# Transposed attention outputs, a Horner rational on VectorE from PSUM, its denominator on GpSimd

### What does this kernel compute?

```python
# B, H, S, D = 4, 8, 768, 48
for t in range(S):
    state = alpha[:, :, t, :, None] * state + np.einsum('bhd,bhe->bhde', k[:, :, t], v[:, :, t])
    y[:, :, t] = np.einsum('bhd,bhde->bhe', q[:, :, t], state)
x = y.transpose(0, 2, 1, 3).reshape(B * S, H * D)          # 3072 x 384
h = x @ w_in                                                # 384 -> 2048
h2, h3 = h * h, h * h * h
P = a[0] + a[1] * h + a[2] * h2 + a[3] * h3
Q = 1.0 + np.abs(b[0]) * np.abs(h) + np.abs(b[1]) * h2
x = (P / (Q + 1e-06)) @ w_out                               # 2048 -> 384
h = x @ w_in2
sp = np.where(h > 20.0, h, np.log1p(np.exp(np.minimum(h, 20.0))))
out = (h * np.tanh(sp)) @ w_out2
```

### What does the change do?

- The attention outputs are made with features on partitions (`Y4`), so the copy and the transposes of y go. ScalarE and VectorE split them into `XA`, and six DMAs per step lay `XA` out in the tiles `X`; the rows of `w_in` are permuted on the host to match. The first layer waits for these DMAs (`x_laid`).
- The state enters the output product directly from `DC`; the block-diagonal copy `DP` goes. The new state is made before the step's output.
- Per block, ScalarE makes |h|, then |b1||h| + |b0|, and -(a3 h + a2). GpSimd multiplies the first two into the denominator's variable part. VectorE goes on with (t + ...) times h twice, reading h from PSUM, and the last Horner step lies in the quotient. The passes `denominator`, `cubic` and the old `numerator` over pairs go.
- The bank of hidden values comes free at `p_made` (VectorE) instead of `h_taken` (ScalarE).

```diff
+            for n in range(BLOCKS):                       # GpSimd
+                t1, t2, _, _ = work(n, 1)
+                e.wait_ge(S["h_k"], n + 1)
...
+                e.tensor_tensor(t2, t2, t1, ALU.mult).then_inc(S["q_made"], 1)
...
+            def lay_x(c):                                 # SyncE
+                e.wait_ge(S["x_low"], c + 1)
+                for to, of in x_place(c):
+                    e.dma_start(to.bitcast(F32), of.bitcast(F32)).then_inc(S["x_laid"], 16)
...
             def y_begin(c):                               # TensorE
-                for a in range(PAIRS):
-                    m = e.matmul(Y[:, a * 2 * DH:(a + 1) * 2 * DH], QK[0:ROWS, c % 2, a, :],
-                                 DP[0:ROWS, a, :], start=a == 0, stop=False)
+                for j in range(PAIRS):
+                    for i, p in HALVES:
+                        m = e.matmul(Y4[p:p + DH, j, :], DC[p:p + DH, j, :], QK[p:p + DH, c % 2, j, :],
+                                     start=j == 0, stop=False)
...
             def y_end(c):
-                for h in range(HEADS):
-                    m = e.matmul(Y[:, h * DH:(h + 1) * DH], SM[:, h % 2, h // 2, :],
-                                 V[:, c % VB, h * DH:(h + 1) * DH],
-                                 start=not carries(c) and h == 0, stop=h == HEADS - 1)
+                for j in range(PAIRS):
+                    for i, p in HALVES:
+                        m = e.matmul(Y4[p:p + DH, j, :], V[:, c % VB, (2 * j + i) * DH:(2 * j + i + 1) * DH],
+                                     SM[:, i, j, :], start=not carries(c) and j == 0, stop=j == PAIRS - 1)
...
-            def transpose_y(c):
-                e.wait_ge(S["y_copied"], c + 1)
-                for j in range(KT):
-                    m = e.transpose(Y[:, j * STEP:(j + 1) * STEP], YN[:, j * P:(j + 1) * P], IDENT[:, :])
-                m.then_inc(S["y_turned"], 1)
...
             def block_in(n):
-                    e.wait_ge(S["x_low"], (i + 1) * SPT)
+                    e.wait_ge(S["x_laid"], 96 * (i + 1) * SPT)
                     if n >= 2:
-                        e.wait_ge(S["h_taken"], n - 1)
+                        e.wait_ge(S["p_made"], n - 1)
...
             def rational(n):                              # ScalarE
-                e.activation(t1, h, ACT.Square).then_inc(S["h_squared"], 1)
-                e.activation(t2, h, ACT.Abs, scale=CF[:, 4:5]).then_inc(S["h_abs"], 1)
+                e.activation(t1, h, ACT.Abs).then_inc(S["h_abs"], 1)
+                e.activation(t2, t1, ACT.Identity, scale=ABS_B1, bias=ABS_B0).then_inc(S["h_k"], 1)
                 e.activation(t3, h, ACT.Identity, scale=NEG_A[3], bias=NEG_A[2]).then_inc(S["h_u"], 1)
-                e.activation(t4, h, ACT.Identity, scale=NEG_A[1], bias=NEG_A[0]).then_inc(S["h_taken"], 1)
...
-            def denominator(n):                           # VectorE
-                e.scalar_tensor_tensor(t2, t1, ABS_B1, t2, ALU.mult, ALU.add).then_inc(S["q_made"], 1)
-            def cubic(n):
-                e.tensor_tensor(t3, t3, t1, ALU.mult).then_inc(S["w_made"], 1)
             def numerator(n):
-                _, _, t3, t4 = work(n)
-                e.tensor_tensor(t4, t3, t4, ALU.add).then_inc(S["p_made"], 1)
+                _, _, t3, t4 = work(n, 1)
+                h = h_bank(n)
+                e.tensor_tensor(t3, t3, h, ALU.mult).then_inc(S["w_made"], 1)
+                e.scalar_tensor_tensor(t4, t3, NEG_A[1], h, ALU.add, ALU.mult).then_inc(S["p_made"], 1)
...
             def quotient(n):
-                e.tensor_tensor(t4, t4 if n < BLOCKS else t3, t1, ALU.mult).then_inc(S["z_made"], 1)
+                    e.scalar_tensor_tensor(t4, t4, NEG_A[0], t1, ALU.add, ALU.mult).then_inc(S["z_made"], 1)
```

More of the change, by code:

```diff
@@ L26 @@
 WCH = KT * P + D_MODEL
-VB = 3
+VB = 2
 GB = 4
@@ L38 @@
 SEMAPHORES = """coef alpha kq x2 x2in y_out
[L39 to L43, removed]
+one_ld ones one_dec ident0 ident mask consts
+neg_a abs_b decayed_kt inv_decay_t inv_decay decayed_q scanned decayed_state masked0 masked1 x_low x_laid
+ln_decay exp_decay k_copied x_high w_high w_low1 w_low2
+k_turned scored state_made y_begun y_made hidden summed
+h_abs h_u h_k e_made q_made w_made p_made logged inverted t_made z_made g_made g_high g_low
 e_clamped n_made x2_out x2_high x2_low out_copied""".split()
@@ L78, in build @@
         WL = sb("WL", [P, FB, WCH], F32R)
-        XH = sb("XH", [P, 2, KT, TILE], F32R)
-        XL = sb("XL", [P, 2, KT, TILE], F32R)
+        X = sb("X", [P, 2, KT, 2, TILE], F32R)
+        XH, XL = X[:, :, :, 0, :], X[:, :, :, 1, :]
+        XA = sb("XA", [P, PAIRS, 2, STEP], F32R)
         T = sb("T", [P, COUPLES * WORK * 2 * TILE])
@@ L101, in build @@
         NEG_A = [CA[:, i:i + 1] for i in range(4)]
-        ABS_B1, ONE_EPS, TWO = CA[:, 4:5], CA[:, 5:6], CA[:, 6:7]
+        ONE_EPS, TWO, ABS_B0, ABS_B1 = (CA[:, i:i + 1] for i in range(4, 8))
         PS = ctx.enter_context(nc.psum_tensor("PS", [P, 8, 512], F32))
@@ L127, in h_bank, with x_place @@
             return bank[3 + n % 2] if n < BLOCKS else bank[4 + n % 4]
[L129 to L132, removed]
+        Y4 = Y.rearrange("p (a n) -> p a n", a=PAIRS)
+        def x_place(c):
+            b, t = (c // SPT) % 2, slice((c % SPT) * STEP, (c % SPT + 1) * STEP)
+            for i, p in HALVES:
+                yield X[i * DH:(i + 1) * DH, b, :, :, t], XA[p:p + DH, 0:KT, :, :]
+                yield X[2 * DH:P, b, i, :, t], XA[p:p + 32, KT, :, :]
+                yield X[2 * DH + 16 * i:2 * DH + 16 * (i + 1), b, 2, :, t], XA[p + 32:p + DH, KT, :, :]
         def g_parts(n):
@@ L154, in pool_program @@
                                 ALU.subtract).then_inc(S["w_low1"], 1)
+            for n in range(BLOCKS):
+                t1, t2, _, _ = work(n, 1)
+                e.wait_ge(S["h_k"], n + 1)
+                if n % 4 == 0 and SPT + n // SPT + 1 < STEPS:
+                    e.wait_ge(S["decayed_q"], SPT + n // SPT + 2)
+                elif n % 4 == 0:
+                    e.wait_ge(S["z_made"], n // 2)
+                elif n % 4 == 1 and SPT + n // SPT < STEPS:
+                    e.wait_ge(S["x_low"], SPT + n // SPT + 1)
+                elif n % 4 == 1:
+                    e.wait_ge(S["g_made"], n // 2)
+                elif n % 4 == 2:
+                    e.wait_ge(S["z_made"], n // 2)
+                elif n % 4 == 3:
+                    e.wait_ge(S["g_made"], n // 2)
+                e.tensor_tensor(t2, t2, t1, ALU.mult).then_inc(S["q_made"], 1)
         def sync_program(e):
@@ L196, in sync_program @@
             load_v(1)
[L197 to L221, removed]
-                if c + 2 < STEPS:
-                    load_alpha(c + 2)
-                if c % SPT == 2 and c >= 14:
-                    i = (c - 14) // SPT
+            for c in range(SPT + 2):
+                load_kq(c + 1)
+                if c:
+                    load_v(c + 1)
+                load_alpha(c + 3)
+                for f in range(4 + 3 * c, min(7 + 3 * c, FB)):
+                    load_w1(f)
+                if c:
+                    lay_x(c - 1)
+            for c in range(SPT + 1, STEPS):
+                if c + 2 < STEPS:
+                    load_kq(c + 2)
+                    load_v(c + 2)
+                if c + 4 < STEPS:
+                    load_alpha(c + 4)
+                lay_x(c)
+                if c % SPT == 0 and c >= 12:
+                    i = (c - 12) // SPT
                     e.wait_ge(S["x2_out"], i + 1)
@@ L283, in scores @@
                 m.then_inc(S["scored"], 1)
[L285 to L294, removed]
             def new_state(c):
@@ L301, in new_state @@
                 if carries(c):
-                    e.wait_ge(S["state1"], left(c) - c // SPB - 1)
+                    for i, p in HALVES:
+                        e.matmul(G1[p:p + DH, 0:PAIRS * DH], IDENT[p:p + DH, p:p + DH],
+                                 DC[p:p + DH, :, :].rearrange("p a n -> p (a n)"), start=True, stop=False)
                 for h in range(HEADS):
@@ L312, in y_begin @@
                     return
-                e.wait_ge(S["d_paired"], 2 * carried(c))
+                e.wait_ge(S["decayed_state"], carried(c))
+                e.wait_ge(S["decayed_q"], c + 1)
                 e.wait_ge(S["x_low"], c)
-                for a in range(PAIRS):
-                    m = e.matmul(Y[:, a * 2 * DH:(a + 1) * 2 * DH], QK[0:ROWS, c % 2, a, :],
-                                 DP[0:ROWS, a, :], start=a == 0, stop=False)
+                for j in range(PAIRS):
+                    for i, p in HALVES:
+                        m = e.matmul(Y4[p:p + DH, j, :], DC[p:p + DH, j, :], QK[p:p + DH, c % 2, j, :],
+                                     start=j == 0, stop=False)
                 m.then_inc(S["y_begun"], 1)
@@ L351, in block_in @@
                     if (n - 4) // 2 * 2 >= BLOCKS:
-                        e.wait_ge(S["w_made"], (n - 4) // 2 + 1)
```

(167 more changed lines are left out.)

60 lines of the change are left out of this document (11 added, 49 removed).

### What did one profiled run look like?

The page is one execution under the profiler, slowest core; times in us unless marked ns, Lnnn a source line. Parts: engine busy times, 40 slices in busy tenths (PEclk is TensorE's granted clock), DMA queues, the critical chain, the costliest instruction groups (busy, mean ns, idle before and its releaser), DMA issues. The chain is left out here.

```text
span 1009.7 us, 14215 instructions
## 1 busy us (share of the span) xinstructions
PE 972.2 (96%) x5296; PEld 825.9 (82%) x5296; DVE 930.6 (92%) x979; ACT 714.6 (71%) x980; POOL 35.0 (3%) x29
## 2 busy tenths in 40 slices
PE   6898999999999999999999897999999999999997
PEld 6676878788787888777877676999999999999996
DVE  5989999899999999989899998999999999999995
ACT  3569888888888898888899974555565555555553
POOL 4540000000000000000000000000000000000000
PEclk8779999999999999999999998999999999999999
DMA  6641111121111211210004231001010010000000
GB/s 172 178 128 40 33 32 32 32 55 55 48 32 32 64 32 49 70 47 11 32 1 141 79 94 63 1 1 63 1 63 1 1 63 1 2 31 1 32 1 31
DMA packets 19315, 46.52 MB, mean 46 GB/s; under 512 B 2864, under 2 KB 9008, under 8 KB 19248
## 3 DMA queue, kind: packets, MB, share of 16 engines
q1 hardware_dynamic: 19248, 45.63, 15.6%
HBM read 36.18 MB, written 9.44 MB: 45 GB/s over the span
## 5 line engine op out<-in xcount | busy, mean ns | idle before, releaser
L358 PE MATMUL PS<-XH,WH 128*128 128x512 f32 x576 | 233.9, 406 | 6.9 <-ACT T L511 6.3
L360 PE MATMUL PS<-XH,WL 128*128 128x512 f32 x576 | 228.3, 396 | 0.0
L359 PE MATMUL PS<-XL,WH 128*128 128x512 f32 x576 | 227.7, 395 | 0.0
L535 ACT ACTIVATE GH<-T 128x1024 fp32r<-128x1024 f32 x96 | 102.3, 1066 | 89.6 <-DVE T L792 89.2
L385 PE MATMUL PS<-WH,GH 128*128 128x384 f32 x384 | 130.3, 339 | 7.6 <-issue 6.1
L358 PEld LDWEIGHTS PS<-XH,WH 128*128 128x128 f32 x576 | 109.2, 190 | 32.9 <-issue 12.9
L387 PE MATMUL PS<-WH,GL 128*128 128x384 f32 x384 | 130.2, 339 | 0.0
L386 PE MATMUL PS<-WL,GH 128*128 128x384 f32 x384 | 129.7, 338 | 0.0
L360 PEld LDWEIGHTS PS<-XH,WL 128*128 128x128 f32 x576 | 108.7, 189 | 24.2
L526 ACT ACTIVATE T<-T,CA 128x1024 f32<-128x1024 f32 x96 | 110.7, 1153 | 21.9 <-issue 10.7
L359 PEld LDWEIGHTS PS<-XL,WH 128*128 128x128 f32 x576 | 109.1, 189 | 18.5
(11 more groups left out here) (68 smaller groups left out, 1538.0 us busy)
## 6 DMA issues: line engine op xcount, KB each, us to landing
LD<-akq SPq DMA_DIRECT2D x48, 192.0 KB, 3.5
T<-w SPq DMA_DIRECT2D x16, 384.0 KB, 5.6
LD<-w SPq DMA_DIRECT2D x16, 384.0 KB, 3.1
LD<-akq SPq DMA_DIRECT2D x48, 96.0 KB, 2.1
V<-v SPq DMA_DIRECT2D x24, 192.0 KB, 3.6
x<-XO SPq DMA_DIRECT2D x6, 768.0 KB, 3.5
QK<-x SPq DMA_DIRECT2D x6, 768.0 KB, 4.5
y<-XO SPq DMA_DIRECT2D x6, 768.0 KB, 3.8
```

What stands on the lines that cost most here:

```text
L358: e.matmul(h, WH[:, f, wk], XH[:, b, k, :], start=k == 0, stop=False)
L359: e.matmul(h, WH[:, f, wk], XL[:, b, k, :], start=False, stop=False)
L360: last = e.matmul(h, WL[:, f, wk], XH[:, b, k, :], start=False, stop=k == KT - 1)
```

### What were the times without the change?

| | |
|---|---|
| time, median of 3 runs | 1014.82 us (1013.86 to 1016.61) |
| profiled execution | 1011.59 us, span 1009.7 us |
| TensorE matmul busy | 972.2 us, 96% |
| VectorE busy | 930.6 us, 92% |
| ScalarE busy | 714.6 us, 71% |
| GpSimd busy | 35.0 us, 3%, nearly all in the first 60 us |
| mean granted TensorE clock | 0.975 of full speed |

### What happened to the run time?

Change in run time: -2.4%.

| | before | after |
|---|---|---|
| time, median | 1014.34 us (4 runs) | 990.09 us (4 runs, 986.85 to 992.88) |
| ratio | 1 | 0.9757, 95% interval 0.9719 to 0.9794 |
| profiled execution | 1011.59 us, span 1009.7 | 991.62 us, span 989.9 |

A forecast was written before the change was run, and what follows sets the result against it. TensorE sets the pace before; afterwards VectorE, slowed by GpSimd, was to bound the first layer's rounds at likeliest 23.8 us, +0.65 us over 20 rounds, +13 us, start about even, second layer unchanged: 1028 us, range 1000 to 1056.

The forecast's parts named there:

- TensorE sets the pace before, VectorE follows just behind: First layer, 130 to 500 us: TensorE issues without gap, round 23.16 us; VectorE 97% busy, about 22.5 us of work.
- TensorE's round falls to about 22 us: First-layer round: transposes of y go, value product gets cheaper, the wider first product gives some back; from 23.16 us.
- The value product: Attention step on TensorE: 128 columns streamed behind loads of 48, about 1.4 us by columns instead of 1.99 us.
- GpSimd's product costs VectorE 0.6 to 1 us four times a round, so VectorE's round becomes 23.1 to 24.7 us: First-layer rounds: VectorE's SBUF passes wait for GpSimd's per-block product, outweighing about 1.8 us of net relief per round.
- The other side: GpSimd falls mostly beside VectorE's PSUM reads; VectorE under 22 us, TensorE sets 22.1, kernel about 994; chance of faster 0.30.
- The banks are freed by VectorE, so its stalls hold TensorE: Hidden layer's PSUM banks, freed by VectorE rather than ScalarE: every VectorE stall also holds TensorE; no separate size given.
- The start is about even: Start of the kernel: saves a copy and a transposition per step, pays DMAs before the first block.
- ScalarE's relief is worth nothing: ScalarE has less work after the change; the forecast counted no gain for it.

### Why was the prediction wrong?

The main cause of the gain: TensorE set the pace of the first layer, the change shortens its round of four blocks and an attention step from 23.15 to 21.00 us, and VectorE, close behind, is relieved enough to follow, because GpSimd's products, which took work off it, lie where they do not hold it. By the starts of its own passes VectorE needs 21.75 us per round with the transposed outputs and its old rational passes, and 20.76 us in the changed kernel. With the products that carry the state joined and nothing else the round was 22.36 us (0.9908 of the time before). With the transposed outputs as well but the old rational function TensorE issued a round in 21.40 us (0.9857), but VectorE, busy all the time and slower per round, held it back to a mean of 21.92 us. VectorE's relief is worth nothing alone: on top of the joined state products the new rational function left the 16 rounds where they were (352.8 us and 355.3 us). On top of the transposed outputs it took them from 350.7 to 337.2 us. With GpSimd's products free to start early the gain was gone: 1024.7 us.

A round of VectorE in the kernel before, from one pass for the low part of x to the next, where it waited for nothing:

```profile
95.39 0.53 DVE L732 TENSOR_TENSOR XL<-PS,XH 128x384 fp32r<-128x384 f32 x1
...
117.00 0.53 DVE L732 TENSOR_TENSOR XL<-PS,XH 128x384 fp32r<-128x384 f32 x1
```

Step by step:

- **TensorE sets the pace before, VectorE follows just behind.** Right. With VectorE relieved and the outputs left alone, VectorE's busy share fell to 93% and TensorE stayed at 99%. The size of VectorE's work was wrong, though. I took 97% busy, which holds for 300 to 400 us (from 130 to 505 us it is 95.6%), as 22.5 us of a 23.16 us round. The trace of the kernel before has rounds of VectorE of 21.61 us, where it was still behind and waited for nothing. A pass of 1024 elements is drawn 1.22 us long but the next starts after 1.14 us, so the busy share overstates the work. VectorE had 1.5 us of slack per round, not 0.7.
- **TensorE's round falls to about 22 us.** The direction was right, the size short: 21.0 us. The largest piece that I left out is the joining of the two products that carry the state, 0.8 us by itself with the move of the products behind them. They stand at different places in the round in the old order and side by side in the new. The value product was put at about 1.4 us and takes 0.97 us; before, it took 1.81 us to the next start, not the 1.99 us that it is drawn long.
- **GpSimd's product costs VectorE 0.6 to 1 us four times a round, so VectorE's round becomes 23.1 to 24.7 us.** This is the step that failed and turned the sign. The mechanism is real: with GpSimd free to start as soon as its input was ready, the quotient took 2105 ns instead of 1278, the mean round was 23.01 us and the kernel took 1024.7 us, slower than before. Even then the loss was 1.9 us per round, less than the 2.4 to 4 us I had charged. But I priced GpSimd's instructions as if they fell at random, and left out the waits ahead of them in the change. Each is held for a value of VectorE's own stream (the decayed q, the low part of x, the quotient, the corrected quotient), and behind each of these VectorE runs two passes that read PSUM. In the changed kernel, from the first round to the end of the layer, no VectorE pass over 1024 elements is longer than 1.28 us, so the 0.6 to 1 us that I charged four times a round came to nothing. The Trainium skill, in "SBUF — State Buffer", section "Who interferes with whom", says that a VectorE instruction with two SBUF inputs contends with a GpSimd instruction that reads SBUF, and one with at most one SBUF input, outside the two-port modes, does not. The traces here agree: with GpSimd's products free to start early against held, 2105 against 1278 ns for a pass of the first kind, 677 against 680 ns for one of the second.
- **The other side, named as GpSimd's instructions falling beside VectorE's PSUM reads, 994 us.** That is the mechanism that happened; 990.09 us was measured. Held as a side case, it was in fact written in the program. That the two times lie so near is partly luck: the round was 1.1 us shorter than the 22.1 us of this case, and the end of the layer, which had no term, took 12.1 us back.
- **The banks are freed by VectorE, so its stalls hold TensorE.** Right, but not during the attention: there TensorE waited for no bank. It shows in the last rounds of the layer, where TensorE waited five times for the pass that frees the bank, 11.7 us in all. Ahead of the longest wait, 4.51 us, VectorE stood 2.76 us before ScalarE's half of a weight split. No run takes these waits away, so that they are the whole of the loss is not shown. GpSimd's holds are not its cause: the stretch took 126.1 us without them. From the last state product to the second layer both kernels with the old rational function and new TensorE order take 116 to 117 us, and all with the new one 125 to 129 us. I had no term for this stretch; without the 9 to 12 us it costs, the gain would have been a third larger or more.
- **The start is about even.** About right for VectorE, which reaches its part of step 6 only 2.0 us earlier. TensorE reaches it 6.4 us earlier, since it runs further ahead. With the outputs alone it gained 0.9 us, with the new rational function alone 2.0 us, and with both but GpSimd not held, 6.4 us again.
- **ScalarE's relief is worth nothing.** No run has it alone; none speaks against it.

### What carries over to other kernels?

When two engines are within a few per cent of each other, price a change as a pair: the half that relieves the second engine is worth nothing alone, and something once the first is relieved below it. When work moves to GpSimd beside a busy VectorE, read the waits in front of each instruction against VectorE's order before charging for the shared access, and put the instructions beside passes that take one input from PSUM. And take an engine's work per round from start to start of one of its passes, in a stretch where it waits for nothing, not from its busy share.

### What did the runs show of the hardware?

- The exclusion works both ways. GpSimd's product took 1.29 us on average when it was placed, and 1.67 us when it was not: the one at 317.03 started while a VectorE pass with two SBUF inputs was running and took 1.81 us, and the VectorE pass after it took 2.32 us. The one at 308.07 started just behind such a pass and took 2.36 us.
- The float32 value product of this kernel, eight heads of 48 features, is issued faster with the 48 columns as weights than as the moving side: its 16 instructions took 0.97 us with weights of 48 columns and 128 moving, 1.81 us (420.21 to 422.02) with weights of 128 columns and 48 moving.
- Two float32 products with 192 moving columns, on rows and columns 0 to 47 and 64 to 111 of the array, took 0.46 us together when they stood next to each other, and 0.45 us each when other work stood between.
